# Clustered attention and two MLPs: the split of the next pair's k moved one block later on ScalarE and on GpSimd

**Profile.** How to read it: one execution, slowest core, us unless ns; L and a number is a source line. 1 busy time by engine, 2 the same in 40 slices (tenths; PEclk the granted TensorE clock), 3 DMA queues, 4 the chain that set the end, 5 groups by cost and what they waited for, 6 DMA issues and landing times.

```text
span 772.3 us, 11715 instructions
## 1 busy us (share of the span) xinstructions
PE 757.2 (98%) x3744; PEld 592.7 (77%) x3744; DVE 523.7 (68%) x896; ACT 455.6 (59%) x818; POOL 259.2 (34%) x270
## 2 busy tenths in 40 slices
PE   6899999999999999999999999999999999999997
PEld 4777676676776888888888888888888888888886
DVE  7899999899766442343334444598777877787775
ACT  4887887887865333343334333376767676666663
POOL 1655655555544930000001444442222222222222
PEclk8999999999999999999999999999999999999999
DMA  8756756765511410000000333200000100010001
GB/s 218 176 129 171 193 116 153 190 159 123 130 54 53 123 27 1 1 2 0 1 0 27 99 92 95 82 14 0 1 1 0 56 1 0 1 54 0 0 0 54
DMA packets 24401, 50.17 MB, mean 65 GB/s; under 512 B 3920, under 2 KB 5968, under 8 KB 24368
## 3 DMA queue, kind: packets, MB, share of 16 engines
q1 hardware_dynamic: 24368, 49.76, 24.9%
HBM read 26.25 MB, written 3.15 MB: 38 GB/s over the span
## 4 chain that ended last, share of the span: by engine, by line
PE 94%; DVE 3%; DMA 2%; issue 1%; SPq 0%; ACT 0%; DVEq 0%; ACTq 0%
PE bank_s L1151 34%; PE bank_o L1065 17%; PE bank_t L1065 17%; PE bank_o L1038 8%; PE bank_t L1022 8%; PE bank_s L998 8%; DMA q_op<-q_lo 1%; DVE neg_max L749 1%; PE bank_o L990 1%; DMA raw_k<-in_kT 0%; PE bank_s L1065 0%; DVE probsT L769 0%; DVE stage L947 0%; PE bank_s L1129 0%; DVE cl_one L742 0%
## 5 line engine op out<-in xcount | busy, mean ns | idle before, releaser
L459 POOL TENSOR_TENSOR g_lo<-el_q,g_hi 128x512 fp32r<-128x512 f32 x48 | 62.5, 1301 | 199.0 <-ACT g_hi L643 199.0
L394 POOL TENSOR_SCALAR probs<-probs,row_inv 128x768 f32<-128x768 f32 x96 | 85.7, 905 | 85.5 <-DVE row_inv L762 85.5
L1022 PEld LDWEIGHTS bank_t<-ident,probs 128*128 128x128 f32 x576 | 65.8, 141 | 32.8 <-POOL probs L394 16.2
L749 DVE TENSOR_REDUCE neg_max<-bank_s 128x1 f32<-128x768 f32 x96 | 87.3, 950 | 0.8 <-PE bank_s L998 0.8
L514 ACT ACTIVATE probs<-bank_s,neg_max 128x768 f32<-128x768 f32 x96 | 85.4, 898 | 3.9 <-DVE neg_max L749 3.7
L998 PE MATMUL bank_s<-k_op,q_op 80*128 80x384 f32 (+1 forms) x384 | 82.2, 356 | 4.7 <-DMA q_op<-q_lo 3.0
L1022 PE MATMUL bank_t<-ident,probs 128*128 128x128 f32 x576 | 82.5, 279 | 3.4 <-DVE probsT L769 1.5
L439 POOL TENSOR_TENSOR win_lo<-stage,win_hi 128x512 fp32r<-128x512 f32 x16 | 21.1, 1322 | 184.4 <-DVE win_hi L879 184.4
L1151 PE MATMUL bank_s<-g_hi,wout_lo 128*128 128x512 f32 x192 | 76.1, 396 | 0.0
L1065 PE MATMUL bank_o<-x_hi,win_lo 128*128 (+1 forms) x192 | 75.7, 394 | 0.0
L1151 PE MATMUL bank_s<-g_lo,wout_hi 128*128 128x512 f32 x192 | 75.6, 394 | 0.0
(11 more groups left out here) (132 smaller groups left out, 1456.6 us busy)
## 6 DMA issues: line engine op xcount, KB each, us to landing
stage<-in_w SPq DMA_DIRECT2D x32, 256.0 KB, 2.8
stage<-in_m SPq DMA_DIRECT2D x32, 256.0 KB, 2.7
k_op<-k_hi SPq DMA_DIRECT2D x32, 192.0 KB, 3.0
q_op<-q_hi SPq DMA_DIRECT2D x16, 384.0 KB, 4.4
k_op<-k_lo SPq DMA_DIRECT2D x16, 192.0 KB, 4.8
q_op<-q_lo SPq DMA_DIRECT2D x16, 192.0 KB, 5.3
v_sb<-in_v SPq DMA_DIRECT2D x16, 192.0 KB, 2.5
out<-stage SPq DMA_DIRECT2D x12, 256.0 KB, 2.2
```

The source lines that it names most:

```text
L394: pool.tensor_scalar(probs[:, t % 4], probs[:, t % 4], row_inv[:, t % 4:t % 4 + 1], 1.0, ALU.mult, ALU.mult).then_inc(normed, 1)
L459: pool.tensor_tensor(g_lo[:, f % NG], el_q[:, f % 4], g_hi[:, f % NG].bitcast(F32), ALU.subtract).then_inc(r_ready, 1)
L749: dve.tensor_reduce(neg_max[:, t % 4:t % 4 + 1], bank_s[:, 2 * (t % 2):2 * (t % 2) + 2, 0:HALF], mybir.AxisListType.XY, ALU.max, negate=Tr ...
L1022: last = pe.transpose(bank_t[:, i, j * P:(j + 1) * P], probs[:, t % 4, k:k + P], ident[:])
```

**Starting point.**

| What | Value |
| --- | --- |
| time, median of 3 runs | 774.2 us (773.27 to 774.6) |
| profiled execution | 774.37 us, span 772.3 us |
| busy over the span: PE, DVE, ACT, POOL | 98%, 68%, 59%, 34% |
| 34 to 200 us (attention): PE, DVE, ACT, POOL busy in 166.0 us | 165.30, 151.23, 134.54, 93.27 us |
| the same stretch: granted TensorE clock, DMA share | 1.00, 0.64 |
| ACT k_hi, waiting for DMA q_op<-q_lo | 5.5 us in total, 5 times, longest 2.0 us |
| duration of k_hi on ACT, k_lo on POOL | 0.84 us, 1.83 us |

**Computes.**

```python
q_assign = np.argmax(np.einsum('bhsd,hcd->bhsc', q_n, c_n), axis=-1)   # q, k, centroids normalized
k_assign = np.argmax(np.einsum('bhsd,hcd->bhsc', k_n, c_n), axis=-1)
mask = q_assign[:, :, :, None] == k_assign[:, :, None, :]
scores = scale * np.matmul(q, k.transpose(0, 1, 3, 2))
scores = np.where(mask, scores, -1000000000.0)
attn = np.exp(scores - np.max(scores, axis=-1, keepdims=True))
attn = attn / (np.sum(attn, axis=-1, keepdims=True) + 1e-09)
x = np.matmul(attn, v)                       # then (B * S, H * D)
h = x @ w_in                                 # first MLP
x = (np.maximum(h, 0.0) + np.log1p(np.exp(-np.abs(h)))) @ w_out
h = x @ w_in2                                # second MLP, g is a rational function of h
out = g(h) @ w_out2
```

**Modification.** In every pair from the second on, k_hi of the next pair is written by ScalarE at the end of the second block (i = 1), behind the two copies to x_hi, where it had been at the end of the first. In the first pair it stays at the end of the second block. GpSimd writes k_lo after the third block's two scalings (i = 2) instead of the second's, in the first pair too. The order of the DMA queue's instructions is unchanged.

```diff
@@ gpsimd, att_block
                 if ahead and i == 0:
                     set_centroids(g + 2)
-                if ahead and i == 1:
+                if ahead and i == 2:
                     low_k(g + 1)
@@ scalar, att_block
                 if i == 0:
                     high_piece(2 * g, 0, g + 1)
-                if ahead and i == 0 and not first:
-                    high_k(g + 1)
-                if first and i == 1:
-                    high_k(1)
                 if not first and i == 1:
                     context_hi(g - 1, 0, 0)
                     context_hi(g - 1, 0, 1)
+                if ahead and i == 1:
+                    high_k(g + 1)
                 if ahead and i == 2:
                     high_q(g + 1)
```

**Effect.** The kernel now needs 0.62% more time.

The changed kernel takes 778.76 us (median of 6 runs, 778.4 to 779.63); the kernel before takes 773.78 us in the same comparison. The ratio is 1.0062, with a 95% interval of 1.0052 to 1.0072: slower by 5.0 us. The profiled execution took 778.4 us, its span is 776.0 us, 3.7 more than the span of before.

A forecast was written before the change was run, and what follows sets the result against it. TensorE was taken to set the pace in the attention part, an undisturbed pair lasting 26.75 us. From 774.2 us, 1.5 us of waiting was to go, giving 772.7; it predicted 772.8 us, range 771.7 to 774.5.

The forecast's parts named there:

- a wait that goes: In attention pairs, k_hi's wait for the second head's copies vanishes when k_hi comes one block later: about 1.5 us gained.
- the price of k_lo's new place: After the third block's scaling GpSimd has 2.56 us free; k_lo takes 1.83, ending some 0.7 before the next scaling.
- The point that ScalarE's second block would take k_hi without harm: Second block: ScalarE has 0.49 us free, k_hi needs 0.84; the next turned copy is a few tenths late, with slack.
- The rival that was named: Late k_lo copies hold up the queue; each pair's first scores wait some 0.5 us: 776.2 us; chance of slower 0.09.

**Why the prediction was wrong.**

It forecast 772.8 us (771.7 to 774.5), faster by some 1.5 us through a wait that goes, and nothing lost. Measured were 778.76 us against 773.78.

**The main cause: k_lo was put under q_lo.** GpSimd's k_lo (1.83 us) now runs while VectorE makes q_lo. The first of q_lo's two pieces, which takes about 0.53 us by itself, is held until k_lo is done and takes 1.47 us; the turned copy behind it comes late, and TensorE, which sets the pace, waits for that. With k_lo alone moved the kernel took 778.38 us, with k_hi alone moved 773.69. With q_lo's instruction replaced by a transpose of the same length it took 773.17, with half of k_lo left out 773.26.

**The failed step: the price of k_lo's new place was put at nothing, since GpSimd has 2.56 us free there and k_lo takes 1.83.** That room was there. But the step looked only at the engine that received the work, and gave VectorE no term. The same stretch of the timeline showed VectorE's q_lo at 164.10 to 165.08, inside GpSimd's hole of 163.35 to 165.91. The trace of before also held the effect itself. In its attention part it stands once: in the first pair the small addition to the row sums waited for the end of k_lo. These rows are VectorE's and GpSimd's of the kernel before, the third the same instruction undisturbed:

```profile
25.03 1.83 POOL L390 TENSOR_TENSOR k_lo<-probsT,k_hi 128x768 fp32r<-128x768 f32 x1
...
26.48 0.40 DVE L756 TENSOR_SCALAR row_sum_g<-row_sum 128x2 f32<-128x2 f32 x1
```

```profile
31.05 0.16 DVE L756 TENSOR_SCALAR row_sum_g<-row_sum 128x2 f32<-128x2 f32 x1
```

0.40 us where 0.16 is usual, ending at 26.88, just behind k_lo's end at 26.86. The old place of k_lo was a good one because nothing of this kind ran there in the later pairs: under it lay VectorE's copies from PSUM (0.55 us) and x_lo, with one input in PSUM (two in 1.14 us), both as long as elsewhere.

In the MLP part of the same trace six instructions of VectorE with both inputs in SBUF take 1.59 to 1.81 us under a subtraction of GpSimd, where 0.68 to 0.74 is usual. These rows show one, of the same kind as q_lo's, a scale-and-combine (SCALAR_TENSOR_TENSOR) of 128 x 512 elements, and what stands around it:

```profile
504.64 1.30 POOL L459 TENSOR_TENSOR g_lo<-el_q,g_hi 128x512 fp32r<-128x512 f32 x1 [5.45 <-ACT g_hi L643]
505.89 1.74 POOL L439 TENSOR_TENSOR wout_lo<-stage,wout_hi 128x512 fp32r<-128x512 f32 x1
...
513.37 1.31 POOL L439 TENSOR_TENSOR wout_lo<-stage,wout_hi 128x512 fp32r<-128x512 f32 x1
```

```profile
504.82 0.75 DVE L923 SCALAR_TENSOR_TENSOR el_p<-el_p,a_neg,bank_t 128x512 f32<-128x512 f32 x1
505.78 0.70 DVE L928 SCALAR_TENSOR_TENSOR el_q<-el_q,el_r 128x512 f32<-128x512 f32 x1 [0.21 <-ACT el_r L654]
506.41 1.78 DVE L931 SCALAR_TENSOR_TENSOR el_p<-el_p,a_neg,el_r 128x512 f32<-128x512 f32 x1
...
515.16 0.74 DVE L931 SCALAR_TENSOR_TENSOR el_p<-el_p,a_neg,el_r 128x512 f32<-128x512 f32 x1
```

L931, with both large inputs in SBUF, takes 1.78 us under a subtraction of GpSimd and 0.74 alone. L923 is the same operation of the same size with one of the two inputs in PSUM (bank_t), and takes 0.75 us under such a subtraction, as in every one of its 46 meetings with g_lo (0.75 us each). So for this operation it is where the inputs lie that decides. GpSimd's subtraction at 505.89 began 0.11 us after VectorE's L928 and took 1.74 us where 1.31 is usual: here GpSimd came second and was held.

The Trainium skill states this as a lock: in "SBUF — State Buffer", section "Who interferes with whom", VectorE and GpSimd share one pair of SBUF ports, an instruction of VectorE with two SBUF inputs contends with one of GpSimd that reads SBUF, and the one that starts first keeps the pair for its whole duration. The traces agree for q_lo: its first piece ends 0.41 to 0.42 us after k_lo, with 1.05 us of k_lo left at its start as with 0.23. These 0.42 us are less than the piece's own 0.53, so about 0.1 us of it is not held. They also agree that copies from PSUM (0.55 to 0.56 us under k_lo) and row maxima from PSUM (0.95 to 0.96 us, 13 times under a GpSimd subtraction of a weight piece) are not held. The held addition has one SBUF input; the same section says that tensor_scalar can contend too, in a mode in which it uses both ports. No trace here shows the mode.

**The size of the loss.** Each held pair costs 0.67 us: 27.41 us against the 26.74 of the kernel with k_hi alone moved. That is less than the 1.47 - 0.53 = 0.94 us of the hold, since VectorE had some slack behind q_lo. Against that kernel's trace, the changed kernel's first cluster scores in the loop come 41.77 - 40.63 = 1.14 us later (the first pair has a hold of its own, one piece of q_lo taking 1.50 us; the start-up also differs a little between executions, and the two were not separated); five periods add 5 x 0.67 = 3.35, and the last held pair 0.67, after which the same scores start at 203.91 us against 198.75. The sum, 5.16 us, is the difference of the two spans, 776.0 - 770.8 = 5.2.

**The predicted gain was mis-sized as well.** The wait of k_hi on the copies was real, and moving k_hi removed it. The term that failed is the 1.5 us that this was to bring. It came from one execution, in which two pairs of six had lost time to the wait. For that execution it even comes out: its span is 772.3 us, and that of the traced execution with k_hi alone moved is 770.8. But at 774.37 us it was slower than each of 25 later runs of the same kernel, whose median is 773.77 and whose spans are 770.8 to 771.7 us, while the traced execution with k_hi alone moved was, at 772.84, the fastest of its ten. With k_hi alone moved, the ratio is 1.0001 (0.9991 to 1.001), so that the gain is at most 0.0009 x 773.8 = 0.7 us and may be nothing. The sum also started from 774.2 us, the median of three runs, where six gave 773.78. How often the wait costs TensorE time in other executions of the kernel before was not traced. The point that ScalarE's second block would take k_hi without harm held.

**The rival that was named did not occur.** The late k_lo copies were to hold up the first scores of each pair through the queue. They did go out 3.3 us later in the pair, but in the changed kernel's attention loop TensorE waited for no copy, only for VectorE (1.9 us in 7 waits). With k_lo just as late but q_lo harmless for it, the kernel took 773.17 us, so the queue was not the cause. The slower side was given a chance of 0.09, for the wrong mechanism.

**What to carry to other kernels.**

Before elementwise work is moved into a hole on GpSimd, write down what VectorE runs in the same stretch: in these traces, work of VectorE with two SBUF inputs waited for the end of GpSimd's subtraction, even though no semaphore ties the two, and the same operation with one input in PSUM did not. Such a hold shows as a longer duration of an instruction that the diff does not touch, not as idle time, so compare mean durations of all groups and the longest beside the median. And a stall read from one trace is sized for that execution only: where its waits are hidden in some rounds and not in others, its price in the median may be far smaller.

**What the runs showed of the hardware.**

- VectorE's scale-and-subtract of 128 x 384 elements from two SBUF inputs was held while a GpSimd subtraction of 128 x 768 ran: 1.47 us against 0.53. The hold went down with the length that GpSimd had left (two pieces 1.11 us against 0.98 with half of it).
- The scale-and-combine of 128 x 512 elements took 1.78 us under a GpSimd subtraction with both inputs in SBUF (0.74 alone), and 0.75 under one with an input in PSUM.
- A GpSimd subtraction of 128 x 512 that began 0.11 us after such a VectorE instruction took 1.74 us where 1.31 is usual.
- A 128 x 384 transpose in VectorE with one SBUF input was not held in the same place: the group's median was 534 ns, and another, of the cluster rows, took 0.57 us under k_lo as elsewhere.
- GpSimd's k_lo was not lengthened by meeting q_lo: 1.83 us in each case; it had always begun first.
